# Dealing 4608 tokens into five groups of nearly equal width

**Profiler page.** The page is one execution under the profiler, slowest core; times in us unless marked ns, Lnnn a source line. Parts: engine busy times, 40 slices in busy tenths (PEclk is TensorE's granted clock), DMA queues, the critical chain, the costliest instruction groups (busy, mean ns, idle before and its releaser), DMA issues.

```text
span 1414.7 us, 25547 instructions
## 1 busy us (share of the span) xinstructions
PE 1391.1 (98%) x9668; PEld 1226.5 (87%) x9668; DVE 782.5 (55%) x1187; ACT 732.2 (52%) x1372; POOL 132.7 (9%) x182
## 2 busy tenths in 40 slices
PE   5999999999999999999999999999999999999998
PEld 3889999999898998989988888888888888888898
DVE  5544353543525335363446696668755795668566
ACT  4646465564656656554544445444544454444453
POOL 0001311312222222222000000000000000000000
PEclk9999999999999999999999999999999999999999
DMA  7844655656556565333156777678776877677898
GB/s 257 287 170 132 190 189 156 230 175 208 188 150 235 171 221 181 109 136 129 47 173 193 254 209 234 198 203 257 222 210 193 265 211 223 193 223 207 283 364 314
DMA packets 194233, 289.79 MB, mean 205 GB/s; under 512 B 43840, under 2 KB 71232, under 8 KB 194112
## 3 DMA queue, kind: packets, MB, share of 16 engines
q1 hardware_dynamic: 194112, 288.16, 63.9%
HBM read 236.32 MB, written 51.77 MB: 204 GB/s over the span
## 4 chain that ended last, share of the span: by engine, by line
PE 95%; DMA 2%; DVE 1%; ACT 1%; issue 0%; SPq 0%; ACTq 0%; DVEq 0%
PE y_ps L753 9%; PE y_ps L751 9%; PE y_ps L752 9%; PE y_ps L801 9%; PE y_ps L802 9%; PE y_ps L803 9%; PE h_ps L801 7%; PE h_ps L803 7%; PE h_ps L802 7%; PE h_ps L734 6%; PE h_ps L736 5%; PE h_ps L735 5%; PE at_ps L663 2%; DMA w_ring<-w_products 1%; PE at_ps L621 1%; PE at_ps L599 1%
## 5 line engine op out<-in xcount | busy, mean ns | idle before, releaser
L1196 DVE TENSOR_TENSOR g_lo<-g_all,g_hi 128x288 fp32r<-128x288 f32 x256 | 121.2, 473 | 346.5 <-ACT g_hi L915 345.3
L751 PE MATMUL y_ps<-g_hi,w_out_hi 128*128 128x288 f32 x1024 | 302.1, 295 | 0.0
L753 PE MATMUL y_ps<-g_hi,w_out_lo 128*128 128x288 f32 x1024 | 301.6, 294 | 0.0
L752 PE MATMUL y_ps<-g_lo,w_out_hi 128*128 128x288 f32 x1024 | 301.4, 294 | 0.0
L909 ACT ACTIVATE g_all<-h_ps 128x288 f32<-128x288 f32 x256 | 105.9, 414 | 244.3 <-PE h_ps L736 243.4
L751 PEld LDWEIGHTS y_ps<-g_hi,w_out_hi 128*128 128x128 f32 x1024 | 192.1, 188 | 0.1
L752 PEld LDWEIGHTS y_ps<-g_lo,w_out_hi 128*128 128x128 f32 x1024 | 192.1, 188 | 0.0
L753 PEld LDWEIGHTS y_ps<-g_hi,w_out_lo 128*128 128x128 f32 x1024 | 192.1, 188 | 0.0
L734 PE MATMUL h_ps<-a_hi,up_hi 128*128 128x288 f32 x512 | 158.4, 309 | 5.8 <-DVE a_lo L1164 5.8
L736 PE MATMUL h_ps<-a_hi,up_lo 128*128 128x288 f32 x512 | 151.3, 295 | 0.0
L735 PE MATMUL h_ps<-a_lo,up_hi 128*128 128x288 f32 x512 | 151.1, 295 | 0.0
(11 more groups left out here) (131 smaller groups left out, 2635.3 us busy)
## 6 DMA issues: line engine op xcount, KB each, us to landing
w_ring<-w_products SPq DMA_DIRECT2D x560, 256.0 KB, 3.0
w_in_raw<-in_moe_w_in SPq DMA_DIRECT2D x32, 1024.0 KB, 5.5
w_products<-w_new SPq DMA_DIRECT2D x112, 256.0 KB, 2.2
v_nat<-in_v SPq DMA_DIRECT2D x16, 640.0 KB, 5.4
kT<-in_k SPq DMA_DIRECT2D x16, 576.0 KB, 5.0
qT<-in_q SPq DMA_DIRECT2D x16, 576.0 KB, 5.7
x_layer<-y_sb SPq DMA_DIRECT2D x64, 144.0 KB, 3.5
w_raw<-in_moe_w_out SPq DMA_DIRECT2D x16, 512.0 KB, 3.8
```

What stands on the lines that cost most here:

```text
L751: nc.tensor.matmul(y_ps[j][:, 0:HT], w_out_hi[:, c, js], gh, start=c == 0, stop=False)
L752: nc.tensor.matmul(y_ps[j][:, 0:HT], w_out_hi[:, c, js], gl, start=False, stop=False)
L753: last = nc.tensor.matmul(y_ps[j][:, 0:HT], w_out_lo[:, c, js], gh, start=False, stop=c == FC - 1)
L1196: nc.vector.tensor_tensor(g_lo1[:, n % 4, :], g_all1[:, n % 2, :], g_hi1[:, n % 4, :].bitcast(F32), ALU.subtract).then_inc(g_lo_ready, 1)
```

**Old kernel.**

| What | Value |
|---|---|
| time, median of 3 runs | 1417.09 us |
| profiled execution: its own time / its span | 1416.84 us / 1414.7 us |
| granted TensorE clock, mean of the span | 0.998 of full speed |
| TensorE matmul (PE) busy | 1391.1 us, 98% |
| VectorE (DVE) busy | 782.5 us, 55% |
| ScalarE (ACT) busy | 732.2 us, 52% |
| TensorE's share of the chain that ended last | 95% |
| 900 to 1300 us: PE busy | 400.00 us of 400 |
| 1340 to 1380 us: PE busy, DMA share | 39.50 us of 40, 1.02 |
| 1380 to 1415 us: PE busy, DMA share | 30.77 us of 35, 0.87 |

**Reference program.**

```python
def _attn_ref(q, k, v, p):                      # q, k, v: 8 x 8 x 576 x 64; p: 8 x 8 x 32 x 64
    p_packed = sm_attn(p, k, v)                 # softmax attention, 32 queries over 576 keys
    return sm_attn(q, p_packed, p_packed)       # 576 queries over the 32 packed rows

def _moe_ref(x, w_in, w_out):                   # x: 4608 x 512, w_in: 512 x 2048, w_out: 2048 x 512
    h = x @ w_in
    sp = np.where(h > 20.0, h, np.log1p(np.exp(np.minimum(h, 20.0))))
    return (h * np.tanh(sp)) @ w_out

def _moe2_ref(x, w_in, w_out):                  # the same shapes
    h = x @ w_in
    return (h - np.tanh(h)) @ w_out

def reference(**kwargs):
    attn_out = _attn_ref(**attn_kwargs)
    x = np.ascontiguousarray(attn_out.transpose(0, 2, 1, 3)).reshape(B * S, H * D)
    x = _moe_ref(x=x, **moe_kwargs)
    return _moe2_ref(x=x, **moe2_kwargs)
```

**Patch.** The tokens of layer 2 are dealt out in other widths. Before, four groups had two tiles of 512 tokens, and a fifth two tiles of 256. Now four groups have two tiles of 464, and the fifth two of 448. The first token of a group comes from a list of sums. The buffers keep their size, and the pieces, their order and the waits are the same.

```diff
--- before.py
+++ after.py
@@ -28,14 +28,12 @@
     PE_G = 2 * NR
     HT = S // 2
     NB = S // 32
-    assert S == 576 and DM == 512 and FF == 2048 and D * 8 == DM
+    assert TOK == 4608 and S == 576 and DM == 512 and FF == 2048 and D * 8 == DM
 
     KC = DM // P
     FC = FF // P
     NT1 = 2 * B
     TN = 512
-    NT2 = TOK // TN
-    NT = NT1 + NT2
     FW = 512
     NF = FF // FW
     PIECE = 1024
@@ -50,7 +48,9 @@
 
 
 
-    NQ = -(-NT2 // 2)
+    NQ = 5
+    WIDTHS = [464] * 4 + [448]
+    FIRSTS = [2 * sum(WIDTHS[:group]) for group in range(NQ)]
     NPAIR = FC // 2
     KH = KC // 2
     UP = NPAIR // 2
@@ -251,7 +251,7 @@
             return u % UG < UP
 
         def width(q):
-            return TN if q < NQ - 1 else TN // 2
+            return WIDTHS[q]
 
         def wait_product(engine, u, product, a):
 
@@ -424,7 +424,7 @@
                         sp.wait_ge(y2_drained, 2 * q + a + 1)
                     else:
                         sp.wait_ge(m_added, 6 * u + ADDED[{(1, 1): 2, (1, 2): 3, (2, 2): 7}[i, j]] + a)
-                    row, first = (2 * a + i - 1) * P, q * 2 * TN + (j - 1) * n
+                    row, first = (2 * a + i - 1) * P, FIRSTS[q] + (j - 1) * n
                     sp.dma_start(out[row:row + P, first:first + n], c_block(u, i, j, a)).then_inc(y2_stored, 16)
 
             def load_x(q):
@@ -438,7 +438,7 @@
                     sp.wait_ge(y1_stored, 16 * KC * NT1)
                 n = width(q)
                 for i, j, product in ((1, 1, 1), (1, 2, 7), (2, 2, 3), (2, 1, 2)):
-                    first = q * 2 * TN + (j - 1) * n
+                    first = FIRSTS[q] + (j - 1) * n
                     sp.dma_start(raw_x(q, product),
                                  x_layer1.rearrange("(c p) n -> p c n", p=P)[:, (i - 1) * KH:i * KH, first:first + n]
                                  ).then_inc(x_in, 16)
```

**After the run.** The edit hardly moved the run time (+0.48%).

The changed kernel took 1423.87 us, the median of 6 runs between 1421.96 and 1425.77, beside 1415.96 us for the kernel before, the median of 6 runs. The ratio is 1.0048 with a 95% interval from 1.0039 to 1.0058: slower by about half a per cent. The profiled executions have spans of 1423.5 and 1414.7 us, so 8.9 us are to be found before rounding. The profiled execution of the changed kernel is the slowest of its six; the medians differ by 7.9 us.

A forecast was written before the change was run, and what follows sets the result against it. TensorE was taken to bound layer 2, its matmul sum unchanged at 689.9 us. Minus 1.5 us of waits and plus 0.3 us at the end, about minus 1.2 us net, plus a less crowded start, gave 1415.5 us, between 1413.2 and 1418.3.

The forecast's parts named there:

- What bounds layer 2: Layer 2: TensorE is the bound, working without a break until the last group, which waits 2.0 us in all.
- the cost of a matmul as a straight line in its columns: Layer 2's matmuls: 0.4167 ns per column plus 13.3 ns each, so their sum stays 689.9 us before and after.
- The waits of the last group: Layer 2's last group: waits for weight blocks should go, minus 1.5 us; the 0.5 us wait for VectorE's addition stays.
- The end: After the last matmul: the last copy out of PSUM, at 448 columns, and its store take some 0.3 us longer.
- The way in which it might be slower: Four narrower groups outrun VectorE or ScalarE; TensorE waits 0.2 us in each of 25 units: 1421.5 us; slower by over 0.3%: 0.07.

**Why the prediction was wrong.**

**Main cause.** Layer 2's matmuls start 208.8 to 210.0 ns apart at 464 columns and 202.7 ns apart at 448, where a straight line through the distances at 256 and 512 columns (120.0 and 226.7 ns) gives 206.7 and 200.0. Over 3,360 matmuls this is 9.5 us in the profiled execution, the slowest of six, on an engine that is hardly ever idle there; some 1.9 us of gaps fell away against it. The kernel went from 1415.96 to 1423.87 us. Two runs show that it is this and not the deal of tokens: with three groups of 512 columns and two of 384, both on the line, the kernel took 1417.13 us beside 1417.04 for the kernel before; and with the changed kernel's widths but 64 of 128 weight columns per load from the second group on (half the rows of those products are left out), 464 columns fell to 206.7 ns and the kernel to 1419.84 us, 2.8 us over the kernel before in place of 7.9. The groups left above the line there, the first and the last, make up 3.0 us by their distances.

**What bounds layer 2: right.** The prediction took TensorE to be the bound, without a break until the last group. It stays so: 100.00 us busy of 100 between 1000 and 1100 us, at the full 2.4 GHz.

**The step that failed: the cost of a matmul as a straight line in its columns.** The prediction measured 512 and 256 columns, drew the line (0.4167 ns per column and 13.3 ns), and put 206.7 ns at 464 and 200 ns at 448. Hence its claim that equal columns and equal matmuls give an equal sum, 689.9 us. The count of pieces and the arithmetic hold. But in the traces 256, 384, 400 and 512 columns are on the line, while 440, 472, 480, 488 and 504 are 3.3 ns above it, 432 is 2.5 above, 464 is 2.1 to 3.3 and 448 is 2.7 above. 416 stood on the line and for a part of its group 1.7 above, and 496 on it in one kernel and 3.3 above in another. The change moved every matmul of layer 2 from two widths that were on the line to two that were not. The points that the line was drawn through could not show this.

**The waits of the last group: right in kind, mis-sized.** The forecast was minus 1.5 us from waits for weight blocks, which the last group wanted every 0.72 us. None of them is left in the last group. But one new wait of 0.5 us came at 944 us, so that the list of TensorE's waits in layer 2 fell from 2.0 to 0.9 us, and by the sum of the distances the gaps in all fell by about 1.9 us. That makes up for a fifth of the 9.5 us.

**The end: right.** The forecast was 0.3 us more for the last copy and store; from the last matmul's start to the end of the span it is 3.35 us after and 2.87 before, 0.5 us more. The last copy took 0.53 us in place of 0.37.

**The way in which it might be slower: wrong.** The prediction saw the danger in VectorE and ScalarE falling behind narrower pieces, 0.2 us in each of 25 units, 1421.5 us in all. That sum is not sound: 25 times 0.2 us on 1415.5 is 1420.5 us, and the four narrower groups have 20 units. TensorE waited for neither engine in the four groups of 464. The time ended on that side, but through TensorE's own distances.

The Trainium skill's page "TensorE: Matmul & The Clock Gate", section "Back-to-back issue gap", gives columns / 2.4 plus about 2.5 ns as the distance of isolated matmuls at the full clock, and says that in a stream of loads and matmuls both operations set it together. By the formula alone 464 and 448 would be as cheap as any width. Layer 2's stream had 13.3 ns above columns / 2.4 at best and 15.5 to 16.7 at 464, and its distance moved at the same 464 columns when the loads took another number of weight columns (213.3 ns with 96, 206.7 with 64), which fits the sentence on both operations and not a fixed addend.

**What stays open.** Why a given width is on the line or above it. The runs rule out DMA traffic and the clock as the cause, a plain rule by multiples of 32, and a load that is simply too long. They show that the number of weight columns takes part; whether it does so by the load, by the narrower result or by the hand-over between a load and the matmul's stream is not shown. At 464 columns the distance changed for good after one wait, from a repeating pattern of 208, 209 and 210 ns to one of 205 and 215 ns, and at 416 from 184 and 189 ns in turn to a pattern of four behind two irregular distances. This fits a pattern between loads and matmuls that settles in one of several ways; that was seen and not tested. The four widths tried that are multiples of 8 but not of 16 (440, 472, 488, 504) all stood 3.3 ns above the line, and those that are multiples of 16 stood on it or above; that too was only seen.

**What to carry to other kernels.**

Where TensorE is never idle, the sum of columns does not fix the time: take the distance between starts of matmuls at the very width that a change will use, from a trace that has it, and don't draw it between two others. 3 ns per matmul is 1.5%, and a kernel of thousands of matmuls pays it thousands of times; here a deal with widths of 512 and 384 kept the old time, and the even one with 464 and 448 did not. Even sizes are worth something only where the uneven ones wait, and the trace before had just 2.0 us of such waits.

**What the runs showed of the hardware that was not expected.**

- **Most mean distances stand on a grid of 3.33 ns, eight cycles of 2.4 GHz.** Averaged over 60 matmuls these were whole numbers of such steps: 226.7 (68), 223.3 (67), 220.0 (66), 216.7 (65), 213.3 (64), 210.0 (63), 206.7 (62), 200.0 (60), 180.0 (54), 173.3 (52), 120.0 (36). For widths that are multiples of 8, as all those tried are, the straight line itself moves by whole steps; what the rows add is that the extra was often none or one step, or two with 96 or 32 weight columns. Other means held for a whole group as well: 208.9, 202.7, 202.2 and 195.8 ns, where the single distances repeat every 3, 5, 3 and 8 matmuls. The single distances stand on no such grid, as 205 and 215 ns in turn at 210.0 show.
- **504 columns cost as much as 512**, 226.7 ns, and 496 columns cost 220.0 ns in one kernel and 223.3 in another.
- **Fewer weight columns can be slower.** At 464 columns, 96 and 32 weight columns gave 213.3 ns, 128 gave 208.8 and 64 gave 206.7, though the load got steadily shorter: 187, 161, 135 and 108 ns for 128, 96, 64 and 32.
- The Trainium skill's page "TensorE: Matmul & The Clock Gate", section "LDWEIGHTS (loading the stationary operand)", puts a load at its columns / 1.2 ns. The steps between the measured loads, 26 to 27 ns for 32 columns, agree with that slope, and each load in the trace stands some 81 ns above it.
